# Attention and two MLP layers on one Trainium2 core: where the second batch's k, v and the fifth tile's q land, and when the later k means are taken

## Chip, core and metric

One core of a Trainium2 chip runs the whole program. The metric is the time of one execution on the device in microseconds (us), as the median of several runs. Times inside an execution come from one profiled run and are counted from the start of its span.

## What is computed

Three stages in float32, cut to what matters:

```python
# q, k, v: (8 batches, 8 heads, 576 tokens, 64)
k_p = k.reshape(B, H, 72, 8, D).mean(axis=3)      # means over 8 neighbouring tokens
v_p = v.reshape(B, H, 72, 8, D).mean(axis=3)
scores = scale * q @ k_p.T; scores -= max         # 576 x 72 per head
attn = exp(scores); attn /= sum + 1e-9
x = (attn @ v_p)          # as (4608 tokens, 512)
h = x @ w_in;  g = h - tanh(h);            x = g @ w_out     # layer 0, 512 -> 2048 -> 512
h = x @ w2_in; g = relu-like ((h+1)^2/4 between -1 and 1);   out = g @ w2_out
```

## The kernel before

The program is written engine by engine with explicit semaphores. The 4608 tokens are 36 tiles of 128 for attention, and 9 chunks of 512 tokens (four tiles) for layer 0. Each operand of the matmuls is split into a high and a low part (`x_hi`, `x_lo`, `wi_hi`, ...), and each product is the sum of three.

Layer 0 goes through 144 steps, 16 for each chunk; a step s has chunk n = s // 16 and slice f = s % 16 of the 2048 columns. `form_h(s)` is 12 matmuls into one bank (L633, L634, L638), `add_y` is 12 more (L652 to L654) that lag two steps behind. Two half steps make a step: even ones hold `form_h`, odd ones `add_y`. ScalarE takes tanh (L1054) and rounds g to its high part (L1060), VectorE subtracts tanh (L858) and forms the low part (L863).

Attention is laid into these half steps. `order` is one list of stages for all engines; each engine walks through it and executes its own part of each stage, in order. Tiles 0 to 3 are done ahead of half step 0. For a tile t from 4 on `base(t)` is its half step b0: scores (L579) and row maxima (L797, L801) at b0 + 1, normalisation at b0 + 2, the transposes of the probabilities P (L588) at b0 + 4, and P times v for a pair of tiles (`attend_pair`, L617) at b0 + 5. A batch has 4.5 tiles. The q of tile 4 is transposed by TensorE (L564); later q's are loaded in eight pieces (`load_q`, L455, two transfers each) and shuffled by VectorE (`shuffle_q`, L788) at b0 - 1.

The means: `pool_k` (L770) is one VectorE reduction per head, of 72 rows by 512. All eight are needed by `transpose_k` (L554), four transposes on TensorE, whose result ScalarE copies to `kT` (L991). For batch 1 the eight stand at half steps 0 to 6 and the transposes at 7. For the batches from the third on the first four stand at b0 - 3, the other four at b0 - 2, where b0 is the base of the batch's first tile, and the transposes at b0. Their target is `k_pool`, which is the first part of `prob0`, the tile that also holds the probabilities; so the first mean waits until the P of the tile before has been transposed. `pool_v` is three additions by GpSimd (L1222 to L1226) at b0 - 4 to b0 + 3.

The loads: SyncE (SP in the profile) issues all of them in the order of `order`. They land in `ring`, six buffers (five after `narrow_ring`, when the last is given to q pieces), taken in turn. `settle` gives each load a buffer and notes which count on which semaphore tells that the tenant before has been read; SyncE waits for that count ahead of the issue, and whatever is behind in its queue waits too. Exceptions are the first four k heads of batches 0 and 1 and the last four v heads of batch 1, which land in `y_buf`. That tile also holds the probabilities and P of tile 1, so the k heads of batch 1 wait for `s_pv` to reach 2:

```python
                if b == 1 and h < KC:
                    e.wait_ge(s_pv, 2)
```

The weights of layer 0 come through the same ring: `split_w_in(0, f)` and `split_w_out(0, f)` are read by ScalarE, which writes `wi_hi` and `wo_hi` (L1039, L1047), then by GpSimd (`wi_lo`, L1231) or VectorE (`wo_lo`, L852). Slice f of w_in is needed at step f of chunk 0, slice f of w_out two steps later. So the upper half of `wo_hi` and `wo_lo` and the last slice of `wi_hi` hold nothing for some 90 us.

After step 143 layer 1 is computed with seven products per group (L688 to L691) in place of eight, and then the output (L714 to L718). It begins at about 860 us.

Of the kernel before, what the change touches and what calls it, by code (L numbers as in the profile page):

```python
# [6 lines left out]
P = 128  # L7


def build(nc, q, k, v, w1_in, w1_out, w2_in, w2_out, x2_scratch, out):  # L10
# [3 lines left out]
    AX = mybir.AxisListType  # L14

    B, H, S, D = q.shape
# [30 lines left out]
    with ctx:  # L47
# [3 lines left out]
        def sem(name):  # L51
            return ctx.enter_context(nc.semaphore(name))
# [8 lines left out]
        def put(name, at, shape, dt=f32):  # L61
# [14 lines left out]
        ident = put("ident", SMALL + 128, [P, P])  # L76
        half = put("half", SMALL + 640, [P, 2])

        y_flat = y_buf[:, :, :].rearrange("p m n -> p (m n)")
        pT = [pT0[:, :, :], y_buf[:, 0:2, :], act_buf[:, :, :]]  # L80
        pair_pT = y_flat.rearrange("p (h n) -> p h n", h=H)
        prob = [prob0[:, :, :],
                y_flat[:, 2 * NT:2 * NT + H * SP].rearrange("p (h s) -> p h s", h=H),
                kT[:, 1, :, :, :].rearrange("p m i s -> p (m i) s")]
        k_pool = prob[0].rearrange("p h s -> p (h s)")[0:SP, 0:H * D]

# [20 lines left out]


        loaded = [sem(f"loaded{i}") for i in range(RING + KC)]
        stored = [sem(f"stored{i}") for i in range(4)]
        stored_last = [sem(f"stored_last{i}") for i in range(4)]
        s_half = sem("s_half")
# [52 lines left out]
        def set_of(t):  # L167
            return t % len(a_ps) if t < TPB else 0
# [24 lines left out]
        def at(slot, stage, *args):  # L193
            side.setdefault(slot, []).append((stage, args))
# [25 lines left out]
        for b in range(2, B):  # L220
            b0 = base(first_tile(b))
            for h in range(H):
                at(b0 - 3 + h // HH, "pool_k", b, h)
                at(b0 - 4 + h, "pool_v", b, h)
            at(b0, "transpose_k", b)
        W_AHEAD = 6
# [97 lines left out]
        q_landed = {}  # L324
        turn, size = 0, RING

        def settle(stage, args, consumed, transfers=1, spare=None):
            nonlocal turn
            i = turn if spare is None else RING + spare
            if spare is None:  # L330
                turn = (turn + 1) % size
            landed[i] += 16 * transfers
            place[stage, args] = (i, landed[i], tenant[i])
            tenant[i] = consumed

        for stage, args in order + [("split_w_out", (1, f)) for f in (FC - 2, FC - 1)]:
            if stage == "pool_k":
                b, h = args
                settle(stage, args, (s_kp, b * H + h + 1), spare=h if b < 2 and h < KC else None)
            elif stage == "pool_v":  # L340
                b, h = args
                by = "vector" if args in V_BY_VECTOR else "gpsimd"
                v_count[by] += 1
                v_seq[args] = (by, v_count[by])
                v_ready[b] = dict(v_count)
                settle(stage, args, (s_vp[by], v_count[by]), spare=h - KC if b == 1 and h >= KC else None)
            elif stage == "transpose_q":
                settle(stage, args, (s_qT_ps, args[0] + 1), transfers=len(tile_halves(args[0])))
            elif stage == "split_w_in":
                settle(stage, args, (s_wi_lo, args[0] * FC + args[1] + 1))  # L350
            elif stage == "split_w_out":
                layer, f = args
                settle(stage, args, (s_wo_lo, layer * FC + f + 1), spare=f % 2 - RING if layer else None)
            elif stage == "narrow_ring":
                q_buf_free = tenant[Q_BUF]
                size, turn = Q_BUF, turn % Q_BUF
            elif stage == "load_q":
                landed[Q_BUF] += 32
                q_landed[args[0]] = landed[Q_BUF]

        def buffer_of(i):
            return ring[:, i, :] if i < RING else y_buf[:, i - RING, :]
# [57 lines left out]
        def sync_program(e):  # L420
            def free(i, consumed):
                if consumed:
                    e.wait_ge(*consumed)
                return buffer_of(i)

            def pool_k(b, h):
                i, _, consumed = place["pool_k", (b, h)]
                buf = free(i, consumed)
                if b == 1 and h < KC:
                    e.wait_ge(s_pv, 2)  # L430
                e.dma_start(buf[0:SP, :], k[b, h, :, :].rearrange("(p j) d -> p (j d)", j=POOL)).then_inc(loaded[i], 16)

            def pool_v(b, h):
                i, _, consumed = place["pool_v", (b, h)]
                buf = free(i, consumed)
                e.dma_start(buf[0:SP, :], v[b, h, :, :].rearrange("(p j) d -> p (j d)", j=POOL)).then_inc(loaded[i], 16)

            def transpose_q(t):
                i, _, consumed = place["transpose_q", (t,)]
                buf = free(i, consumed)  # L440
                for b, row, tok, n in tile_halves(t):
                    e.dma_start(buf[row:row + n, :].rearrange("p (h d) -> p h d", h=H),
                                q[b, :, tok:tok + n, :].rearrange("h s d -> s h d")).then_inc(loaded[i], 16)

            def load_q(t, piece):
                a, i = divmod(piece, 2)
# [61 lines left out]
            part = {"pool_k": pool_k, "pool_v": pool_v, "transpose_q": transpose_q, "load_q": load_q, "split_w_in": split_w_in,  # L508
                    "split_w_out": split_w_out, "narrow_ring": narrow_ring, "load_w_raw": load_w_raw,
                    "load_x_raw": load_x_raw}  # L510
            for stage, args in order:
                if stage in part:
                    part[stage](*args)
            for i in range(R7):
# [25 lines left out]
        def tensor_program(e):  # L540
# [5 lines left out]
            def transpose_k(b):  # L546
                bank = a_ps[0][:, 1, :]
                e.wait_ge(s_kp, (b + 1) * H)
                if b > 0:
                    e.wait_ge(s_pT[1], k_after(b))  # L550
                    if b > 1 and k_after(b) % 2 == 0:
                        e.wait_ge(s_x_lo, k_after(b))
                for m in range(PAIRS):
                    i = e.transpose(bank[:, m * SP:(m + 1) * SP], k_pool[:, m * P:(m + 1) * P], ident[0:SP, 0:SP])  # L554
                i.then_inc(s_kT_ps, 1)

            def transpose_q(t):
                slot, count, _ = place["transpose_q", (t,)]
                buf, bank = buffer_of(slot), a_ps[set_of(t)][:, 0, :]
                e.wait_ge(loaded[slot], count)  # L560
                if before(t):
                    e.wait_ge(s_x_lo, before(t))
                for m in range(PAIRS):
                    i = e.transpose(bank[:, m * P:(m + 1) * P], buf[:, m * P:(m + 1) * P], ident[:, :])  # L564
                i.then_inc(s_qT_ps, 1)
# [195 lines left out]

        def vector_program(e):
            def pool_k(b, h):
                slot, count, _ = place["pool_k", (b, h)]
                buf = buffer_of(slot)
                e.wait_ge(loaded[slot], count)
                if b and h == 0:
                    e.wait_ge(s_pT_ps, 2 * k_after(b))
                src = buf[0:SP, :].rearrange("p (j d) -> p d j", j=POOL)
                e.reduce_sum(k_pool[:, h * D:(h + 1) * D], src, AX.X).then_inc(s_kp, 1)  # L770

            def pool_v(b, h):
                if (b, h) not in V_BY_VECTOR:
# [207 lines left out]
        def scalar_program(e):  # L981
# [230 lines left out]
        def gpsimd_program(e):  # L1212
            def pool_v(b, h):
                by, n = v_seq[b, h]
                if by != "gpsimd":
                    return
                slot, count, _ = place["pool_v", (b, h)]
                buf, dst = buffer_of(slot), v_pool[:, b % 2, h * D:(h + 1) * D]
                e.wait_ge(loaded[slot], count)
# [145 lines left out]
```

## Time and profile before

| | |
|---|---|
| median of 3 runs | 1726.28 us (1725.78 to 1726.66) |
| the profiled execution | 1728.76 us |
| its span, first to last instruction | 1727.0 us |
| TensorE (PE) busy | 1684.2 us, 98% |
| VectorE (DVE) busy | 995.5 us, 58% |
| ScalarE (ACT) busy | 564.8 us, 33% |
| GpSimd (POOL) busy | 338.8 us, 20% |
| mean granted TensorE clock | 0.992 of full |
| DMA | 163.00 MB, 94 GB/s on average |

A row of the trace gives a start, a duration, the engine, the line of the program, the operation, out<-in by the names of tiles, and how many instructions were merged into it (x4). In brackets stands how long the engine had been idle before it and what released it. A matmul's own duration (0.39 us) is longer than the distance between two (0.23 us), since they are pipelined. The granted clock is 1.00 at 2.4 GHz and 0.5 at 1.2 GHz; in a slice it is the mean.

### The profile page before, as it was taken

The numbers are of one execution on the slowest core, as the hardware profiler recorded it, in microseconds if no ns is written. First come the engines' busy times: TensorE is split into PE (matmuls) and PEld (weight loads), VectorE is DVE, ScalarE is ACT, GpSimd is POOL, SyncE is SP. The second block draws the span as 40 slices with busy tenths as digits, with TensorE's granted clock in tenths as the row PEclk, the third lists the DMA queues.
The fourth block names the chain that finished last, engine by engine and source line by source line (L and its number), as shares of the span: only waits on it lengthen the run. The fifth ranks groups of instructions, "written<-read, shape, count | busy, mean of one in ns | idle before, by whom it ended". The sixth has DMA issues, their size and how long they took to land.

```text
span 1727.0 us, 22750 instructions
## 1 busy us (share of the span) xinstructions
PE 1684.2 (98%) x8376; PEld 1433.7 (83%) x8376; DVE 995.5 (58%) x1572; ACT 564.8 (33%) x1039; POOL 338.8 (20%) x413
## 2 busy tenths in 40 slices
PE   8999999999999999999999999999999999999999
PEld 6787887887878878788888887888888888888988
DVE  8555446446364464544344778657657657657654
ACT  3342222222222222222234444333333334333332
POOL 5411103002030030210033665202202202202000
PEclk9999999999999999999999999999999999999999
DMA  5432112022121121210223644544543543544541
GB/s 158 117 87 72 27 30 72 9 56 49 31 67 24 27 62 37 62 38 13 74 67 99 225 153 128 185 119 112 177 122 110 183 123 110 183 122 114 150 118 65
DMA packets 166766, 163.00 MB, mean 94 GB/s; under 512 B 86080, under 2 KB 102464, under 8 KB 166656
## 3 DMA queue, kind: packets, MB, share of 16 engines
q1 hardware_dynamic: 161136, 143.46, 29.9%
q0 software_dynamic: 5520, 18.09, 2.8%
q8 instruction: 67, 1.10, 0.3%
q14 instruction: 43, 0.35, 0.1%
HBM read 127.93 MB, written 33.55 MB: 94 GB/s over the span
## 4 chain that ended last, share of the span: by engine, by line
PE 87%; DVE 7%; issue 2%; DMA 1%; ACT 1%; SPq 0%; POOL 0%; DVEq 0%; ACTq 0%
PE y_banks L652 7%; PE h_ps L633 7%; PE h_ps L634 7%; PE y_banks L654 7%; PE y_banks L653 7%; PE h_ps L638 7%; PE h_ps L688 6%; PE h_ps L691 6%; PE h_ps L689 6%; PE y_banks L716 5%; PE y_banks L718 5%; PE y_banks L714 5%; DVE prob L770 2%; PE a_banks L716 2%; PE a_banks L718 2%
## 5 line engine op out<-in xcount | busy, mean ns | idle before, releaser
L858 DVE TENSOR_TENSOR act_buf<-h_ps,act_buf 128x512 f32<-128x512 f32 x144 | 99.3, 690 | 361.3 <-ACT act_buf L1054 361.3
L688 PE MATMUL h_ps<-c_hi,w_ring 128*128 128x384 f32 x672 | 227.7, 339 | 17.0 <-DVE u L901 6.3
L1054 ACT ACTIVATE act_buf<-h_ps 128x512 f32<-128x512 f32 x144 | 86.0, 597 | 450.6 <-PE h_ps L638 450.4
L652 PE MATMUL y_banks<-g_hi,wo_hi 128*128 128x512 f32 x576 | 230.3, 400 | 0.0
L633 PE MATMUL h_ps<-x_hi,wi_hi 128*128 128x512 f32 x576 | 230.1, 399 | 0.0
L689 PE MATMUL h_ps<-c_hi,w_ring 128*128 128x384 f32 x672 | 226.9, 338 | 0.0
L634 PE MATMUL h_ps<-x_hi,wi_lo 128*128 128x512 f32 x576 | 226.3, 393 | 0.0
L654 PE MATMUL y_banks<-g_hi,wo_lo 128*128 128x512 f32 x576 | 225.7, 392 | 0.0
L653 PE MATMUL y_banks<-g_lo,wo_hi 128*128 128x512 f32 x576 | 225.6, 392 | 0.0
L925 DVE SCALAR_TENSOR_TENSOR r<-r 128x384 f32<-128x384 f32 x192 | 137.5, 716 | 118.8 <-ACT r L1119 118.5
L691 PE MATMUL h_ps<-c_lo,w_ring 128*128 128x384 f32 x672 | 172.5, 337 | 0.0
L1128 ACT ACTIVATE g_hi<-r 128x384 fp32r<-128x384 f32 x192 | 100.7, 524 | 209.0 <-DVE r L927 209.0
L688 PEld LDWEIGHTS h_ps<-c_hi,w_ring 128*128 128x128 f32 x672 | 126.2, 188 | 38.7 <-issue 25.3
L638 PE MATMUL h_ps<-x_lo,wi_hi 128*128 128x512 f32 x576 | 154.2, 390 | 0.0
L718 PE MATMUL y_banks<-wo_lo,g_hi 128*128 128x512 f32 x384 | 152.1, 396 | 0.0
L714 PE MATMUL y_banks<-wo_hi,g_hi 128*128 128x512 f32 x384 | 151.7, 395 | 0.0
L716 PE MATMUL y_banks<-wo_hi,g_lo 128*128 128x512 f32 x384 | 151.7, 395 | 0.0
L689 PEld LDWEIGHTS h_ps<-c_hi,w_ring 128*128 128x128 f32 x672 | 126.2, 188 | 11.0
L1119 ACT ACTIVATE r<-h,half 128x384 f32<-128x384 f32 x144 | 88.6, 615 | 132.6 <-DVE h L909 120.1
L652 PEld LDWEIGHTS y_banks<-g_hi,wo_hi 128*128 128x128 f32 x576 | 108.7, 189 | 25.7 <-issue 4.5
L633 PEld LDWEIGHTS h_ps<-x_hi,wi_hi 128*128 128x128 f32 x576 | 109.3, 190 | 22.9 <-issue 1.1
L654 PEld LDWEIGHTS y_banks<-g_hi,wo_lo 128*128 128x128 f32 x576 | 108.7, 189 | 23.3
(146 smaller groups left out, 2729.7 us busy)
## 6 DMA issues: line engine op xcount, KB each, us to landing
w_ring<-w_sums SPq DMA_DIRECT2D x280, 256.0 KB, 2.7
w_sums<-w_ring SPq DMA_DIRECT2D x56, 256.0 KB, 2.0
x_raw<-x_scratch SPq DMA_DIRECT2D x6, 1536.0 KB, 8.4
ring<-in_v SPq DMA_DIRECT2D x60, 144.0 KB
ring<-in_moe_w_out SPq DMA_DIRECT2D x32, 256.0 KB
x_scratch<-y_buf POOLq DMA_DIRECT2D x32, 256.0 KB, 2.7
ring<-in_k SPq DMA_DIRECT2D x56, 144.0 KB
ring<-in_q SPq DMA_DIRECT2D x496, 16.0 KB
```

What stands on the lines that cost most here:

```text
L633: e.matmul(bank, wi_hi[:, f, c, :], x_hi[:, n % 2, c, :], start=c == 0, stop=False)
L634: e.matmul(bank, wi_lo[:, f, c, :], x_hi[:, n % 2, c, :], start=False, stop=False)
L638: i = e.matmul(bank, wi_hi[:, f, c, :], x_lo[:, n % 2, c, :], start=False, stop=c == KC - 1)
L652: e.matmul(y_ps[m], wo_hi[:, f, part], hi, start=first, stop=False)
L653: e.matmul(y_ps[m], wo_hi[:, f, part], lo, start=False, stop=False)
L654: i = e.matmul(y_ps[m], wo_lo[:, f, part], hi, start=False, stop=last)
L688: e.matmul(bank, w[:, 0, c, :], c_hi[:, r, c, :], start=opens and c == 0, stop=False, skip_group_check=True)
L689: e.matmul(bank, w[:, 1, c, :], c_hi[:, r, c, :], start=False, stop=False, skip_group_check=True)
L691: done = e.matmul(bank, w[:, 0, c, :], c_lo[:, r, c, :], start=False, stop=c == 1, skip_group_check=True)
L714: e.matmul(bank, hi, wo_hi[:, f, :], start=opens, stop=False)
L716: e.matmul(bank, lo, wo_hi[:, f, :], start=False, stop=False)
L718: done = e.matmul(bank, hi, wo_lo[:, f, :], start=False, stop=closes)
```

## The change

Batch 1's k and v land in tiles of their own, `k_wait` and `v_wait`, which lie in the upper halves of `wo_hi` and `wo_lo`, and the q of tile 4 in `q_wait`, in the last slice of `wi_hi`. Each of the three kinds has one semaphore. The 18 transfers are issued without a wait, behind the load of w_out(0, 2), and no longer take turns in the ring, so the loads after them get other buffers. SyncE's queue gets an order of its own: loads are sorted by the place in `order` at which the tenant before is read (`starts`); all else keeps its place. ScalarE waits before it writes slices 8 to 15 of `wo_hi` (all k and v means of batch 1) and slice 15 of `wi_hi` (tile 4's transposes).

From batch 2 on `k_pool` lies in `pT0[0:SP, 1, :]`, a half of the first tile of P that is only used for tiles 0 to 3, and the means stand at b0 - 10 to b0 - 3, one in each half step. The first waits for `s_pv` to reach 4 and a count of `s_kT`.

```diff
+        k_wait, v_wait = (put(n, WO + i * 32768 + FC // 2 * 2048, [P, H, NT]) for i, n in enumerate(("k_wait", "v_wait")))
+        q_wait = put("q_wait", WI + (FC - 1) * 2048, [P, NT])
...
-        k_pool = prob[0].rearrange("p h s -> p (h s)")[0:SP, 0:H * D]
+        k_pool = [prob[0].rearrange("p h s -> p (h s)")[0:SP, 0:H * D]] * 2 + [pT0[0:SP, 1, :]] * (B - 2)
...
+        waiting = {"k": sem("waiting_k"), "v": sem("waiting_v"), "q": sem("waiting_q")}
...
-                at(b0 - 3 + h // HH, "pool_k", b, h)
+                at(b0 - 10 + h, "pool_k", b, h)
                 at(b0 - 4 + h, "pool_v", b, h)
...
+        starts, last_read = {}, [-1] * (RING + KC)
...
+            starts[stage, args] = last_read[i]
+            last_read[i] = now
...
+        WAITED = [("pool_k", (1, h)) for h in range(H)] + [("transpose_q", (TPB,))] + [("pool_v", (1, h)) for h in range(H)]
+        for now, (stage, args) in enumerate(order + [("split_w_out", (1, f)) for f in (FC - 2, FC - 1)]):
+            starts[stage, args] = now
+            if stage == "pool_k" and args[0] == 1:
+                pass
...
+        staged_from = max(starts[FIRST] for FIRST in [("split_w_out", (0, 2)), ("split_w_in", (0, 5))])
+        starts.update((load, staged_from + 0.5) for load in WAITED)
+        sync_order = sorted(order, key=lambda item: starts[item])
...
             def pool_k(b, h):
+                if b == 1:
+                    e.dma_start(k_raw(b, h)[0:SP, :], k[b, h, :, :].rearrange("(p j) d -> p (j d)", j=POOL)).then_inc(
+                        waiting["k"], 16)
+                    return
                 i, _, consumed = place["pool_k", (b, h)]
                 buf = free(i, consumed)
-                if b == 1 and h < KC:
-                    e.wait_ge(s_pv, 2)
...
-            for stage, args in order:
+            for stage, args in sync_order:
...
         def vector_program(e):
             def pool_k(b, h):
-                slot, count, _ = place["pool_k", (b, h)]
-                buf = buffer_of(slot)
-                e.wait_ge(loaded[slot], count)
-                if b and h == 0:
+                buf = k_raw(b, h)
+                e.wait_ge(*k_landed(b, h))
+                if b == 1 and h == 0:
                     e.wait_ge(s_pT_ps, 2 * k_after(b))
+                elif b >= 2 and h == 0:
+                    e.wait_ge(s_pv, TPB)
+                    e.wait_ge(s_kT, b)
...
             def split_w_in(layer, f):
+                if layer == 0 and f == FC - 1:
+                    e.wait_ge(s_qT_ps, TPB + 1)
...
             def split_w_out(layer, f):
+                if layer == 0 and f >= FC // 2:
+                    e.wait_ge(s_kp, 2 * H)
+                    e.wait_ge(s_vp["gpsimd"], v_ready[1]["gpsimd"])
```

The loads of v and q, TensorE's transposes and GpSimd's additions read their buffers through functions like `k_raw` and wait for all transfers of a kind (`k_landed`: 16 for each of the 8 heads).

## Rows read from the trace of the kernel before

**Rows 1.** View of waits, TensorE: line, releaser, us in total, times, longest.

```profile
PE a_banks L554 <- DVE prob L770: 11.0, 7, 2.6
PE a_banks L564 <- DMA ring<-in_q: 6.7, 2, 3.5
```

**Rows 2.** View of windows: busy us (x instructions) per engine, PEclk, DMA share, GB/s.

```profile
10.00:20.00 10.00, 8.58 (x51) 7.57 (x50) 7.08 (x10) 3.85 (x7) 6.58 (x13) 0.71 0.81 211
...
50.00:60.00 10.00, 5.93 (x25) 4.63 (x24) 4.41 (x7) 4.08 (x8) 6.15 (x11) 0.83 0.69 143
60.00:70.00 10.00, 10.00 (x48) 7.64 (x47) 3.56 (x5) 2.96 (x5) 3.29 (x5) 0.83 0.41 97
...
170.00:180.00 10.00, 7.42 (x34) 5.96 (x33) 6.41 (x10) 1.92 (x4) 2.61 (x4) 0.83 0.20 48
...
720.00:730.00 10.00, 7.85 (x31) 5.90 (x29) 6.32 (x8) 1.93 (x4) 3.43 (x6) 0.83 0.29 91
```

**Rows 3.** Timeline of SyncE's queue, 28 to 75 us.

```profile
29.72 0.34 SPq L466 DMA_DIRECT2D ring<-in_moe_w_out  x1
...
39.47 1.13 SPq L431 DMA_DIRECT2D y_buf<-in_k  x3
...
51.09 1.38 SPq L442 DMA_DIRECT2D ring<-in_q  x2
...
59.23 2.70 SPq L455 DMA_DIRECT2D ring<-in_q  x6
...
66.88 1.86 SPq L455 DMA_DIRECT2D ring<-in_q  x4
```

**Rows 4.** The chain that ended last, 51 to 83 us: start, us, what.

```profile
51.84 5.57 DMA ring<-in_q
...
58.57 0.43 PE y_banks L652
...
74.05 0.23 PE y_banks L652
...
82.26 0.98 PE a_banks L579 x8
```

**Rows 5.** Timeline of TensorE at the fifth tile.

```profile
53.48 0.47 PE L554 MATMUL a_banks<-ident,prob 72*128 72x72 f32 x4 [0.56 <-DVE prob L770]
57.45 1.12 PE L564 MATMUL a_banks<-ident,ring 128*128 128x128 f32 x4 [3.51 <-DMA ring<-in_q]
```

**Rows 6.** Timelines of VectorE, then of ScalarE (last row), 42 to 53 us.

```profile
42.03 1.08 DVE L770 TENSOR_REDUCE prob<-y_buf 72x64 f32<-72x512 f32 x1 [0.95 <-DMA y_buf<-in_k]
...
49.40 0.67 DVE L863 TENSOR_TENSOR g_lo<-act_buf,g_hi 128x512 fp32r<-128x512 f32 x1
...
51.36 0.69 DVE L852 TENSOR_TENSOR wo_lo<-ring,wo_hi 128x512 fp32r<-128x512 f32 x1 [0.30 <-ACT wo_hi L1047]
52.39 1.03 DVE L770 TENSOR_REDUCE prob<-ring 72x64 f32<-72x512 f32 x1 [0.34 <-DMA ring<-in_k]
...
42.08 0.60 ACT L1054 ACTIVATE act_buf<-h_ps 128x512 f32<-128x512 f32 x1 [2.84 <-PE h_ps L638]
```

**Rows 7.** Timelines of VectorE and of GpSimd at 69 us.

```profile
69.02 1.23 DVE L863 TENSOR_TENSOR g_lo<-act_buf,g_hi 128x512 fp32r<-128x512 f32 x1
...
68.96 0.73 POOL L1222 TENSOR_TENSOR y_buf<-y_buf 72x256 f32<-72x256 f32 x1
```

**Rows 8.** Timeline of VectorE, 140 to 190 us.

```profile
144.73 0.69 DVE L858 TENSOR_TENSOR act_buf<-h_ps,act_buf 128x512 f32<-128x512 f32 x1 [4.15 <-ACT act_buf L1054]
...
150.17 0.69 DVE L858 TENSOR_TENSOR act_buf<-h_ps,act_buf 128x512 f32<-128x512 f32 x1 [3.53 <-ACT act_buf L1054]
...
156.65 0.69 DVE L858 TENSOR_TENSOR act_buf<-h_ps,act_buf 128x512 f32<-128x512 f32 x1 [1.86 <-ACT act_buf L1054]
...
162.09 0.69 DVE L858 TENSOR_TENSOR act_buf<-h_ps,act_buf 128x512 f32<-128x512 f32 x1 [2.17 <-ACT act_buf L1054]
...
169.19 3.84 DVE L770 TENSOR_REDUCE prob<-ring 72x64 f32<-72x512 f32 x4 [1.29 <-DMA ring<-in_k]
```

More of the change, by code:

```diff
@@ L334, in settle @@
             tenant[i] = consumed
-        for stage, args in order + [("split_w_out", (1, f)) for f in (FC - 2, FC - 1)]:
-            if stage == "pool_k":
+        WAITED = [("pool_k", (1, h)) for h in range(H)] + [("transpose_q", (TPB,))] + [("pool_v", (1, h)) for h in range(H)]
[3 more added lines that the diff above has]
+                pass
+            elif stage == "pool_k":
                 b, h = args
@@ L345, in build @@
                 v_ready[b] = dict(v_count)
-                settle(stage, args, (s_vp[by], v_count[by]), spare=h - KC if b == 1 and h >= KC else None)
-            elif stage == "transpose_q":
+                if b != 1:
+                    settle(stage, args, (s_vp[by], v_count[by]))
+            elif stage == "transpose_q" and args[0] < TPB:
                 settle(stage, args, (s_qT_ps, args[0] + 1), transfers=len(tile_halves(args[0])))
@@ L359, in build, with k_raw, k_landed, v_raw @@
                 q_landed[args[0]] = landed[Q_BUF]
+        staged_from = max(starts[FIRST] for FIRST in [("split_w_out", (0, 2)), ("split_w_in", (0, 5))])
+        starts.update((load, staged_from + 0.5) for load in WAITED)
+        sync_order = sorted(order, key=lambda item: starts[item])
+        def k_raw(b, h):
+            return k_wait[:, h, :] if b == 1 else buffer_of(place["pool_k", (b, h)][0])
+        def k_landed(b, h):
+            return (waiting["k"], 16 * H) if b == 1 else (loaded[place["pool_k", (b, h)][0]], place["pool_k", (b, h)][1])
+        def v_raw(b, h):
+            return v_wait[:, h, :] if b == 1 else buffer_of(place["pool_v", (b, h)][0])
+        def v_landed(b, h):
+            return (waiting["v"], 16 * H) if b == 1 else (loaded[place["pool_v", (b, h)][0]], place["pool_v", (b, h)][1])
+        def q_raw(t):
+            return q_wait[:, :] if t == TPB else buffer_of(place["transpose_q", (t,)][0])
+        def q_raw_landed(t):
+            parts = len(tile_halves(t))
+            return (waiting["q"], 16 * parts) if t == TPB else (loaded[place["transpose_q", (t,)][0]], place["transpose_q", (t,)][1])
         def buffer_of(i):
@@ L426, in pool_k @@
             def pool_k(b, h):
+                if b == 1:
+                    e.dma_start(k_raw(b, h)[0:SP, :], k[b, h, :, :].rearrange("(p j) d -> p (j d)", j=POOL)).then_inc(
+                        waiting["k"], 16)
+                    return
                 i, _, consumed = place["pool_k", (b, h)]
                 buf = free(i, consumed)
-                if b == 1 and h < KC:
-                    e.wait_ge(s_pv, 2)
                 e.dma_start(buf[0:SP, :], k[b, h, :, :].rearrange("(p j) d -> p (j d)", j=POOL)).then_inc(loaded[i], 16)
             def pool_v(b, h):
+                if b == 1:
+                    e.dma_start(v_raw(b, h)[0:SP, :], v[b, h, :, :].rearrange("(p j) d -> p (j d)", j=POOL)).then_inc(
+                        waiting["v"], 16)
+                    return
                 i, _, consumed = place["pool_v", (b, h)]
@@ L438, in transpose_q @@
             def transpose_q(t):
-                i, _, consumed = place["transpose_q", (t,)]
-                buf = free(i, consumed)
+                if t < TPB:
+                    i, _, consumed = place["transpose_q", (t,)]
+                    free(i, consumed)
+                landed_at = q_raw_landed(t)[0]
                 for b, row, tok, n in tile_halves(t):
-                    e.dma_start(buf[row:row + n, :].rearrange("p (h d) -> p h d", h=H),
-                                q[b, :, tok:tok + n, :].rearrange("h s d -> s h d")).then_inc(loaded[i], 16)
+                    e.dma_start(q_raw(t)[row:row + n, :].rearrange("p (h d) -> p h d", h=H),
+                                q[b, :, tok:tok + n, :].rearrange("h s d -> s h d")).then_inc(landed_at, 16)
             def load_q(t, piece):
@@ L553, in transpose_k @@
                 for m in range(PAIRS):
-                    i = e.transpose(bank[:, m * SP:(m + 1) * SP], k_pool[:, m * P:(m + 1) * P], ident[0:SP, 0:SP])
+                    i = e.transpose(bank[:, m * SP:(m + 1) * SP], k_pool[b][:, m * P:(m + 1) * P], ident[0:SP, 0:SP])
                 i.then_inc(s_kT_ps, 1)
             def transpose_q(t):
-                slot, count, _ = place["transpose_q", (t,)]
-                buf, bank = buffer_of(slot), a_ps[set_of(t)][:, 0, :]
-                e.wait_ge(loaded[slot], count)
+                buf, bank = q_raw(t), a_ps[set_of(t)][:, 0, :]
+                e.wait_ge(*q_raw_landed(t))
                 if before(t):
@@ L763, in pool_k @@
             def pool_k(b, h):
-                slot, count, _ = place["pool_k", (b, h)]
-                buf = buffer_of(slot)
-                e.wait_ge(loaded[slot], count)
-                if b and h == 0:
+                buf = k_raw(b, h)
+                e.wait_ge(*k_landed(b, h))
+                if b == 1 and h == 0:
                     e.wait_ge(s_pT_ps, 2 * k_after(b))
+                elif b >= 2 and h == 0:
+                    e.wait_ge(s_pv, TPB)
+                    e.wait_ge(s_kT_ps, b)
                 src = buf[0:SP, :].rearrange("p (j d) -> p d j", j=POOL)
-                e.reduce_sum(k_pool[:, h * D:(h + 1) * D], src, AX.X).then_inc(s_kp, 1)
+                e.reduce_sum(k_pool[b][:, h * D:(h + 1) * D], src, AX.X).then_inc(s_kp, 1)
             def pool_v(b, h):
@@ L1216, in pool_v @@
                     return
-                slot, count, _ = place["pool_v", (b, h)]
-                buf, dst = buffer_of(slot), v_pool[:, b % 2, h * D:(h + 1) * D]
-                e.wait_ge(loaded[slot], count)
+                buf, dst = v_raw(b, h), v_pool[:, b % 2, h * D:(h + 1) * D]
+                e.wait_ge(*v_landed(b, h))
                 if b >= 2 and h == 0:
```

## The prediction, made before the changed kernel was run

> **What bounds the kernel now.** I read the page first: TensorE is busy for 98% of the span. So time can only come from the few microseconds in which it stands still, and from stretches in which its clock is halved. The view of waits names the first [rows 1]: 11.0 us in seven waits of the k transposes (L554) for VectorE's k means (L770), and 6.7 us in two waits of the q transposes (L564) for a load of q. The second layer has waits of its own, which no line of the change touches. The windows name the second [rows 2]: the granted clock is 0.83 in the slices 50 to 60, 60 to 70, 170 to 180 and 720 to 730 us, that is, part of each slice ran at 1.2 GHz instead of 2.4. In three of the four TensorE also stood still (busy 5.93, 7.42 and 7.85 of 10 us), and the fourth follows one of them. At full clock one 512-column matmul takes 0.23 us, at the lower 0.43 [rows 4].
>
> **Part 1, the second batch's loads and the fifth tile's q.** Before, they go through the ring, or through y_buf behind a wait for attention (s_pv). SyncE issues the k of head 1 only at 39.47 and the q of tile 4 at 51.09 us [rows 3], because each waits for the reader of its buffer, and everything behind it in the queue waits too. TensorE was at the k transposes early enough to idle 0.56 us, and then 3.51 us for q [rows 5].
> After, 16 loads of 144 KB and two halves of one q tile (256 KB) are issued right behind w_out(0,2), which goes out at 29.72 us [rows 3], without any wait. Issue: 14 instructions ahead of q at about 0.41 us each (1.13 us for the three at 39.47 [rows 3] gives 0.38, and there is some time between two) put q's issue at about 35.5 us, all 18 end near 37.5 us. Data: 16 x 0.144 + 0.256 = 2.6 MB; the slice from 10 to 20 us moved 211 GB/s under a dense queue of such loads [rows 2], so 12 us, landed by about 43 us; at the 140 GB/s of the slice 50 to 60, 18 us, so 49 us. TensorE asks for q at about 53.4 us. Even the slow end is in time. The loads of w_in and w_out that stood ahead are still ahead; the next ones (w_out(0,3), w_in(0,6)) leave near 38 us. The price of the issue block on SyncE is therefore nothing: its cover is that no load behind it is read before w_out(0,3)'s split, which stood at 51.36 us and even with everything early cannot come before its half step, about 50 us [rows 6].
> The k transposes then depend on VectorE's own work. Three losses on its chain of work go. The first tanh is ready at 42.08 + 0.60 = 42.68 us, but its subtraction waited for a k mean that began at 42.03, after 0.95 us of waiting for its load, and took 1.08: to 43.11, so 0.41 us. The gaps of 0.30 and 0.34 us before the rows at 51.36 and 52.39 wait for loads, directly or through ScalarE [rows 6]. The last mean ended at 53.42; minus 1.05 that is 52.4 us, and TensorE asks at 53.48 - 0.56 = 52.9 us [rows 5]. So both idles go, 0.56 + 3.51 = 4.1 us, with only 0.5 us in hand.
> With them should go the low clock that follows them. It holds 0.17 of two slices of 10 us [rows 2], 3.4 us of work lost at most; the twelve add_y matmuls alone paid 12 x 0.20 = 2.4 us [rows 4]. I take 3.0, as some of the slow stretch lay under the idle.
> New waits: ScalarE's w_out splits of chunks 8 to 15 wait for the k and v means of batch 1, its w_in split 15 for tile 4's transposes. Queued behind them are its tanh and g roundings, and behind those VectorE and TensorE. But the first such split stands at half step 15 and the last mean at half step 9 (GpSimd), three steps of 24 matmuls at 0.23 us or 16 us apart, so I cost them at nothing; without that room it would be the lateness of the v means, one for one.
> **The neighbour.** GpSimd's v sums no longer wait for loads, so they run densely beside VectorE from 43 us. The row at 69.02 shows a g_lo subtraction of 1.23 us that started with a v sum at 68.96 [rows 7], against 0.67 for the one at 49.40 [rows 6]. Bounds: no hit, 0, or three hits (w_out(0,3) and two g_lo subtractions) of 0.6 us, 1.8 less the 0.5 in hand, 1.3 us of new idle. I take 0.4, nearer the lower end, because the 0.67 at 49.40 was itself beside v sums and undisturbed. The Trainium skill, "SBUF — State Buffer", section "SBUF: two separate sides", says that a VectorE instruction with two SBUF inputs and a GpSimd instruction exclude each other for the whole instruction. The row at 69.02 agrees. By that rule the upper end, 1.3 us, would be the term rather than 0.4, and the sum 0.9 us less.
>
> **Part 2, the later k means.** Each batch from the third has eight means of about 1.0 us (3.84 for four [rows 8]). They stood four and four in two neighbouring half steps just before the transposes that need them, since k_pool lay in the probabilities' tile and had to wait for the tile before. Six of the seven L554 waits are these: 11.0 - 0.56 = 10.4 us, the longest 2.6 [rows 1], which is the 2.58 us missing from the slice 170 to 180 [rows 2], with a load waited for as well (1.29 us before 169.19 [rows 8]). After, one mean stands in each of the eight half steps from b0 - 10 to b0 - 3, into the idle half of the P tile. The work is the same 48 means; what matters is whether each finds a gap. For batch 2 these are the half steps of about 140 to 163 us, and VectorE's gaps there are 4.15, 3.53, 1.86 and 2.17 us [rows 8], 11.7 us for 8 us of means. The tightest place is two means between the normalisation and the next subtraction, 2.0 us into a gap of 2.17. A mean that overran by a few tenths would delay a subtraction whose result TensorE needs only two matmul groups later (about 5 us), so it costs nothing. The last mean is done two half steps ahead of the transposes. So all 10.4 us go.
> **The loads** of these k are sorted by the time at which their buffer was last read, and the ring holds five; each is therefore issued about five readings, over 10 us, ahead. Moved past them are the q pieces, two transfers each at 0.45 us (2.70 for six [rows 3]): a wait for a free buffer now stands in front of some. That buffer is released several half steps ahead of the shuffle that needs the q, so nothing.
> The low clock at 170 to 180 and at 720 to 730 goes with the idles of 2.58 and 2.15 us in them [rows 2]. 0.17 x 10 = 1.7 us each is the most; part lay under the idle, so 1.5 each, 3.0.
>
> **Sum.** 4.1 + 3.0 - 0.4 + 10.4 + 3.0 = 20.1 us. The profiled execution took 1728.76 us with a span of 1727.0; it becomes 1708.7. The median of the runs shown, 1726.28, lies 2.5 us lower, so 1706.2 us. The cost of the unknowns: -1.3 to +0.4 for the neighbour, -1 to +0.8 for the clock; and the second layer has clock losses of its own whose place may move, one way or the other, 1.7 us each. Own range 1703 to 1709.
>
> **Rivals.**
> *The startup wait only moves* (0.13). The next load that is late is tile 5's q. Its pieces need tile 4's q transposes, and the last are queued behind loads that wait for weight splits of half steps 8 and 9. Before, they were all issued by 66.88 + 1.86 = 68.7 us and used by scores at 82.26 [rows 3, 4], 13.5 us later. After, TensorE is 7 us earlier, while the last pieces wait until about 65 us, issue until 67.3 and need up to 5.6 us like tile 4's (5.57 from 51.84 [rows 4]); scores come at 75.3. 2 us in hand, less 0.7 for the shuffle. If that fails by 2 to 3 us and the clock falls with it, 3 more: 5.5 us lost, 1711.7 us. For it: the thin margin. Against it: only two of TensorE's waits are for q at all [rows 1], the first tile's and the fifth's.
> *The later means bring their own stall* (0.09): the means do not find the gaps, so the row maxima, normalisation or g_lo of the tile before the batch come late and TensorE stands at another line. Then part 2 gives nothing: 1706.2 + 13.4 = 1719.6 us. The gaps in [rows 8] speak against it. That the later k means are still read too late because their P half is not free is in this case; it is read last by the fourth tile, long before.
> *Queue blocking, slower than before* (0.03): SyncE, now waiting for ring buffers ahead of q pieces, delivers one q tile late in each of the batches 2 to 7. Price from the fifth tile's rows: 3.5 us of idle and 1.5 of low clock, six times 5.0 = 30 us, against 20.1 gained: 1736.1 us. It decides only when a free buffer comes within some 4 us of the shuffle; the gains are gone from 3.4 us per batch on. The ring's order speaks against it.
> *It does not do what it says* (0.03): the bulk of loads delays w_in(0,5) or w_out(0,2) and the gain in the chunks is offset; within 0.2% of before, about 1726 us.
>
> **How the numbers follow.** 0.72 for the forecast, and 0.13, 0.09, 0.03, 0.03. A measurement of this kernel can tell about 0.2% (3.5 us) from no change. The first three cases are faster: 0.94; same 0.03; slower 0.03. The range takes in the forecast's own and reaches the first rival, 1702 to 1713 us, 0.85 of the chance less the tails.
>
> **What would show it.** L554 and L564 gone from TensorE's waits (or under 1 us); the k means as eight single rows with gaps before each batch; granted clock 1.00 in the windows from 50 to 850 us; scores of tile 4 about 7 us earlier, the change to the second layer about 20 us earlier. Wrong if a new TensorE wait over 1 us stands at L579, L588, L652 or their successors, if VectorE waits for in_k, or if the k transposes of batch 1 still idle.

## The result, and the profile after

| | before | after |
|---|---|---|
| median of 6 runs | 1726.47 us (1722.99 to 1729.87) | 1712.83 us (1709.13 to 1714.97) |
| the profiled execution | 1728.76 us | 1711.95 us |
| its span | 1727.0 us | 1710.2 us |
| ratio of the runs | | 0.9925, 95% interval 0.9909 to 0.9941 |

The change makes the kernel faster, by 13 us (10 to 16), where 20 were forecast. (One correction to the change as quoted above: the second wait ahead of the later means is on `s_kT_ps`, the count of TensorE's k transposes, not on `s_kT`.)

TensorE's waits after, in the same view as [rows 1]:

```profile
PE h_ps L733 <- DVE h L966: 8.2, 10, 1.1
PE h_ps L733 <- DVE u L948: 6.0, 6, 2.2
PE h_ps L733 <- DVE h L961: 5.1, 8, 0.9
PE a_banks L609 <- DMA ring<-in_q: 3.4, 1, 3.4
PE h_ps L683 <- DVE x_lo L885: 2.5, 1, 2.5
```

The k transposes (now L600) are gone from the list: the 11.0 us of [rows 1] are zero. The q transposes (L609) keep one wait, the first tile's, and have lost the fifth's. The first three rows lie in the second layer. New is the last: 2.5 us at L683, the low-part matmuls of the very first `form_h`, for `x_lo`. No step of the prediction has this wait. The windows after:

```profile
40.00:50.00 10.00, 7.54 (x26) 5.72 (x25) 6.68 (x9) 1.70 (x3) 3.30 (x7) 0.83 0.82 205
50.00:60.00 10.00, 10.00 (x51) 8.31 (x50) 8.04 (x11) 5.05 (x11) 9.45 (x12) 1.00 0.14 34
60.00:70.00 10.00, 9.98 (x55) 7.65 (x53) 6.89 (x10) 3.43 (x7) 6.70 (x10) 1.00 0.37 93
170.00:180.00 10.00, 10.00 (x50) 8.34 (x50) 5.90 (x10) 2.92 (x5) 1.75 (x4) 1.00 0.34 79
700.00:710.00 10.00, 10.00 (x53) 8.31 (x52) 5.59 (x8) 2.89 (x6) 6.18 (x12) 1.00 0.43 125
```

Against [rows 2], the slices 50 to 70 and 170 to 180 us now have a granted clock of 1.00, as has 700 to 710, where the last batch's k transposes now stand; but the slice 40 to 50 has 0.83, and TensorE is busy for 7.54 of its 10 us. So the idles there are gone, and one idle and one stretch at 1.2 GHz stand at an earlier place. Who is late there is seen on VectorE:

```profile
36.66 1.41 DVE L899 TENSOR_TENSOR wo_lo<-ring,wo_hi 128x512 fp32r<-128x512 f32 x2
41.67 1.01 DVE L817 TENSOR_REDUCE prob<-k_wait 72x64 f32<-72x512 f32 x1 [3.60 <-DMA k_wait<-in_k]
42.60 0.68 DVE L885 TENSOR_TENSOR x_lo<-a_banks,x_hi 128x512 fp32r<-128x512 f32 x1
```

VectorE stood for 3.60 us ahead of the first k mean of batch 1, for its load, and the subtraction that makes `x_lo` of tile 3 is behind that mean in its queue. The loads, in SyncE's queue:

```profile
29.40 0.33 SPq L512 DMA_DIRECT2D ring<-in_moe_w_out  x1
29.77 0.40 SPq L466 DMA_DIRECT2D k_wait<-in_k  x1
...
31.03 2.02 SPq L466 DMA_DIRECT2D k_wait<-in_k  x5
...
34.33 0.38 SPq L466 DMA_DIRECT2D k_wait<-in_k  x1
...
35.62 1.38 SPq L488 DMA_DIRECT2D q_wait<-in_q  x2
37.04 1.21 SPq L475 DMA_DIRECT2D v_wait<-in_v  x2
38.30 0.35 SPq L512 DMA_DIRECT2D ring<-in_moe_w_out  x1
```

The load of head 0 left at 29.77 us, the last of the eight k at 34.33. All eight count on one semaphore, and every k mean waits for all of them (`16 * H`). Before, the first mean waited for its own load only. And TensorE:

```profile
43.33 1.88 PE L683 MATMUL h_ps<-x_lo,wi_hi 128*128 128x512 f32 x4 [2.46 <-DVE x_lo L885]
...
56.88 0.42 PE L600 MATMUL a_banks<-ident,prob 72*128 72x72 f32 x4
57.13 0.60 PE L609 MATMUL a_banks<-ident,q_wait 128*128 128x128 f32 x4
60.39 1.20 PE L624 MATMUL a_banks<-kT,pT 128*64 128x144 f32 x16
```

The fifth tile's q is transposed without a wait at 57.13 us; before, that was at 57.45 [rows 5]. By then nearly all that the earlier q gains had been lost again, in the wait ahead of the row at 43.33 and in the slow matmuls behind it.

Where the time went can be read from three marks in each profiled execution: the first matmul of `form_h`, tile 4's scores, and the first product of the second layer.

| us | start to `form_h`(0) | to tile 4's scores | to the second layer | to the end |
|---|---|---|---|---|
| before | 39.0 | 24.6 | 876.0 | 787.4 |
| after | 38.8 | 21.6 | 861.6 | 788.2 |
| gained | 0.2 | 3.0 | 14.4 | -0.8 |

The sum is 16.8 us, as the spans say. The timed runs say 13 because the profiled execution of before was 2.3 us above the median of its kernel, that of after 0.9 us below.

### The profile page after: what moved, and what is told of

Read it like the earlier page. It is cut to its first block, busy times and chain, and to the rows that moved or that the text cites. A ratio compares the mean times of both kernels' runs of the same rounds, so it can differ in the third digit from the quotient of the medians.

```text
span 1710.2 us, 22756 instructions
## 1 busy us (share of the span) xinstructions
PE 1675.4 (98%) x8376; PEld 1426.6 (83%) x8376; DVE 995.4 (58%) x1572; ACT 565.3 (33%) x1039; POOL 332.2 (19%) x413
## 4 chain that ended last, share of the span: by engine, by line
PE 89%; DVE 5%; issue 3%; ACT 1%; DMA 1%; SPq 0%; POOL 0%; ACTq 0%
PE y_banks L697 8%; PE h_ps L678 8%; PE h_ps L683 8%; PE h_ps L679 8%; PE y_banks L699 8%; PE y_banks L698 8%; PE h_ps L733 6%; PE h_ps L734 6%; PE h_ps L736 6%; PE y_banks L761 5%; PE y_banks L759 5%; PE y_banks L763 4%; DVE r L972 2%; PE a_banks L763 2%; PE a_banks L761 2%
## 5 line engine op out<-in xcount | busy, mean ns | idle before, releaser
L972 DVE SCALAR_TENSOR_TENSOR r<-r 128x384 f32<-128x384 f32 x192 | 133.8, 697 | 121.5 <-ACT r L1171 121.3
L683 PE MATMUL h_ps<-x_lo,wi_hi 128*128 128x512 f32 x576 | 155.0, 391 | 2.5 <-DVE x_lo L885 2.5
L734 PEld LDWEIGHTS h_ps<-c_hi,w_ring 128*128 128x128 f32 x672 | 126.2, 188 | 10.9
L683 PEld LDWEIGHTS h_ps<-x_lo,wi_hi 128*128 128x128 f32 x576 | 108.3, 188 | 26.0 <-DVE x_lo L885 2.9
```

The source lines that it names most:

```text
L683: i = e.matmul(bank, wi_hi[:, f, c, :], x_lo[:, n % 2, c, :], start=False, stop=c == KC - 1)
L734: e.matmul(bank, w[:, 1, c, :], c_hi[:, r, c, :], start=False, stop=False, skip_group_check=True)
```

## The experiments

Nine kernels, two of them twice, and the changed kernel once more, in three series, each with runs of the kernel before on the same chip. Runs of one kernel differ by several us, and the profiled executions show two sources: the second layer took 785.1 to 790.6 us with the same code, and the wait at `form_h`(0) was 2.5 us in one execution of the changed kernel and 5.5 in another. The first mark, the start of `form_h`(0), lay at 37.7 to 39.6 us. So ratios with their intervals are used for the worth of a kernel, and the marks for the place.

| kernel | ratio to before (95%) | `form_h`(0) to tile 4's scores | to the second layer |
|---|---|---|---|
| changed, first and again | 0.9925 (0.9909 to 0.9941), 0.9910 (0.9895 to 0.9926) | 21.6, 24.6 | 861.6, 861.6 |
| a semaphore for each k head, twice | 0.9875 (0.9857 to 0.9893), 0.9869 (0.9848 to 0.9889) | 17.3, 17.3 | 861.3, 861.3 |
| k loads first | 0.9874 (0.9859 to 0.9890) | 18.1 | 861.3 |
| both of these | 0.9893 (0.9878 to 0.9908) | 17.3 | 861.3 |
| idle filled, twice | 0.9878 (0.9862 to 0.9894), 0.9895 (0.9879 to 0.9912) | 20.9, 23.5 | 861.7, 861.7 |
| first mean behind `x_lo` | 0.9902 (0.9883 to 0.9920) | 24.4 | 861.6 |
| loads alone | 1.0006 (0.9995 to 1.0017) | 22.3 | 878.4 |
| loads alone, a semaphore for each k head | 0.9972 (0.9960 to 0.9983) | 17.3 | 878.1 |
| later means alone | 0.9915 (0.9898 to 0.9931) | 22.9 | 861.4 |
| plain order of the queue | 0.9925 (0.9912 to 0.9938) | 20.8 | 862.5 |

**A semaphore for each k head.**

```diff
-        waiting = {"k": sem("waiting_k"), ...}
+        waiting_k = [sem(f"waiting_k{h}") for h in range(H)]
...
-            return (waiting["k"], 16 * H) if b == 1 else ...
+            return (waiting_k[h], 16) if b == 1 else ...
```

> Theory: the new stall at L683 (2.5 us for x_lo, then a stretch at 1.2 GHz) exists because the eight k loads of batch 1 share one semaphore, so that VectorE's first mean waits for all eight, 3.6 us, in front of the subtraction that forms x_lo of tile 3. With a semaphore for each head the first mean waits for its own load alone: idle at the x_lo wait under 0.3 us, granted clock 1.00 from 40 to 60 us, and 3.5 to 4 us less than the changed kernel (2.5 idle and 1.3 of clock). Rival: the 18 transfers share the DMA engines, so that the first k lands hardly before the last; then the first mean still waits over 2 us and less than 1 us is gained.

VectorE's timeline of this kernel, the first, the last two k means and what lies between the first and `x_lo`:

```profile
38.19 1.07 DVE L818 TENSOR_REDUCE prob<-k_wait 72x64 f32<-72x512 f32 x1
39.18 0.67 DVE L886 TENSOR_TENSOR x_lo<-a_banks,x_hi 128x512 fp32r<-128x512 f32 x1
...
49.78 1.07 DVE L818 TENSOR_REDUCE prob<-k_wait 72x64 f32<-72x512 f32 x1
...
51.37 1.07 DVE L818 TENSOR_REDUCE prob<-k_wait 72x64 f32<-72x512 f32 x1
```

and its windows:

```profile
40.00:50.00 10.00, 10.00 (x45) 8.27 (x44) 9.10 (x13) 3.93 (x7) 1.71 (x2) 1.00 0.94 228
50.00:60.00 10.00, 10.00 (x60) 8.08 (x59) 6.49 (x8) 4.01 (x9) 9.30 (x15) 1.00 0.11 32
```

The mean starts at 38.19 with no wait, `x_lo` at 39.18, and TensorE is busy for all 20 us at full clock. The rival, that the shared engines deliver the first k no earlier than the last, is out. The last mean ends at 51.37 + 1.07 = 52.4 us, which is the very time that the prediction worked out for VectorE's chain, and the transposes, which begin at 52.73, do not wait. The gain is larger than the 3.5 to 4 us expected: repeated on one chip with the changed kernel,

> The changed kernel once more, on the same chip as the next three, since the effects at issue (1 to 4 us) are as large as the spread between its runs (1709.1 to 1715.0). Theory: 0.992 to 0.993 of the kernel before; the spread comes from the second layer, whose length in the profiles so far is 785.1 to 790.6 us for identical code there, while the stretch from tile 4's scores to the second layer is 861.2 to 862.5 us in all kernels with the spread means. Rival: the earlier ratio was an unlucky chip, and it is 0.988 here like the kernels with an earlier first mean.

> The per-head semaphore in the changed kernel again. Theory: 0.9875 to 0.9895 of before, and 3 to 6 us less than the changed kernel on the same chip. Rival: under 2 us less.

the medians were 1713.93 and 1706.69 us. The changed kernel's repeat shows why, in its waits from 36 to 64 us:

```profile
DVE prob L817 <- DMA k_wait<-in_k: 6.6, 1, 6.6
...
PE h_ps L683 <- DVE x_lo L885: 5.5, 1, 5.5
```

Here VectorE waited for 6.6 us and TensorE for 5.5. The wait varies: over the profiled executions with the shared semaphore and v among the k loads that of the mean was 3.6, 4.4, 4.5, 4.5, 5.5, 5.6 and 6.6 us. The profile of after shown above is the mildest of them. Two things differ: in the repeat VectorE came to the mean at 37.1 us, 1.0 earlier than in the profile of after, and the eighth k was there at 43.7 us, 2.0 later. The expectation for the repeat of the changed kernel missed a little on its ratio (0.9910, where 0.992 to 0.993 was written), and put the whole spread on the second layer; part of it is this wait.

**The k loads issued ahead of v and q**, with the shared semaphore.

```diff
-        starts.update((load, staged_from + 0.5) for load in WAITED)
+        starts.update((load, staged_from + (0.4 if load[0] == "pool_k" else 0.5)) for load in WAITED)
```

> Same semaphore for all eight k, but the eight are issued ahead of v and q. Theory (the first mean needs all eight): they are issued by 33 us, 1.2 MB at 150 to 200 GB/s have landed at 37 to 39 us instead of 41.7, the wait of the first mean falls from 3.6 to under 1 us, and most of the 3.8 us is gained. Rival (shared engines and latency set it): the wait falls by less than half and the clock still drops.

```profile
39.67 1.06 DVE L817 TENSOR_REDUCE prob<-k_wait 72x64 f32<-72x512 f32 x1 [1.58 <-DMA k_wait<-in_k]
```

This row of VectorE's timeline shows the first mean's wait down to 1.58 us, not quite under 1 as expected, and TensorE's idle at L683 to 0.5 us; the ratio is that of the first experiment. That the stall comes from waiting for all eight is therefore shown from two sides.

**Both together.**

> A semaphore for each of batch 1's k heads and the k loads issued ahead of v and q. Theory: no wait at x_lo, full clock from 40 us to the second layer, and 4 us less than the changed kernel, about 1708 to 1709 us. Rival: VectorE's chain is then the limit at batch 1's k transposes (0.5 us in hand), a wait of 0.5 us or more stands there, and only 3 us are gained.

Its median is 1709.34 us. Its profiled execution has the same 17.3 us up to tile 4's scores as the semaphores alone, its ratio (0.9893) lies in or beside their intervals, so nothing is added: with a semaphore for each head the order of the loads no longer matters. The rival's wait at the k transposes does not appear.

**The idle filled.** 22 matmuls that compute nothing that is read, between the high and the low part of the first `form_h`:

```diff
+                if s == 0:
+                    warm(22)
                 if f == 0:
                     e.wait_ge(s_x_lo, x_pieces(n))
```

> 22 idle-filling matmuls between the high and the low part of the first form_h, about 2.4 us, where TensorE waits for x_lo. They compute nothing that is read. Theory: the low clock from 43.3 to 46.7 us follows from the idle; filled, it stays at 2.4 GHz, and 1.3 us are gained while the wait itself stays. Rival: it falls for another reason (the transposes and small matmuls before), then nothing is gained and the time is that of the changed kernel within 0.3 us.

> 22 filling matmuls again. By the profile they bring only 0.9 us up to the second layer (the clock's 1.7 less some overrun), yet the timed runs were some 5 us faster than the changed kernel on another chip. Theory of the clock alone: 1 to 2 us less than the changed kernel here. Rival (the later start pattern shifts the second layer into a better phase): 4 us or more again.

In the first execution the fill covered most of the wait (TensorE's timeline):

```profile
40.42 2.58 PE L589 MATMUL h_ps<-ident 128*128 128x256 bf16 x22
43.91 1.19 PE L685 MATMUL h_ps<-x_lo,wi_hi 128*128 128x512 f32 x4 [0.92 <-DVE x_lo L887]
```

and the clock of the slice 40 to 50 stayed at 1.00. In the second the wait was longer:

```profile
39.67 2.58 PE L589 MATMUL h_ps<-ident 128*128 128x256 bf16 x22
44.15 1.62 PE L685 MATMUL h_ps<-x_lo,wi_hi 128*128 128x512 f32 x4 [1.90 <-DVE x_lo L887]
```

1.90 us of idle were left, and the slice 40 to 50 has 0.83. This fits the theory that the low clock follows from the idle, but two executions do not show it, for in the run with the plain order of the queue (below) an idle of 3.2 us stood at the same place and the clock stayed at 1.00. Over all profiled executions the clock fell here in five, with 1.9 to 5.5 us of idle at the first three `form_h`, and stayed at 1.00 in those with 0.9, 0.5 or none and in that with 3.2. What filling is worth by itself stays unsettled. In the first series the interval of the ratio (0.9862 to 0.9894) ends just below both of the changed kernel's, and 1.3 us were expected; in the second it was 1710.87 us against 1713.93 for the changed kernel on the same chip, between what the theory (1 to 2 us) and the rival (4 or more) gave, with overlapping intervals of the ratios.

**The first mean behind `x_lo`**, semaphore shared.

```diff
-        then("pool_k", 1, 0)
         then("attend", 3)
+        then("pool_k", 1, 0)
```

> The first k mean of batch 1 stands behind the x_lo subtraction of tile 3 instead of ahead of it; the semaphore is still the shared one. Theory: the wait for x_lo goes, but VectorE still begins its means at 41.7 us, about 3 us later than planned, so its chain reaches g_lo of step 0 and the k transposes late: TensorE idles 1 to 3 us at the first add_y or at the transposes instead, and 1 to 3 us are gained. Rival (only the place in the queue mattered): all of the 3.8 us is gained.

TensorE's and then VectorE's timeline:

```profile
48.36 0.77 PE L678 MATMUL h_ps<-x_hi,wi_hi 128*128 128x512 f32 x1 [4.09 <-DVE act_buf L905]
```

```profile
44.59 1.01 DVE L817 TENSOR_REDUCE prob<-k_wait 72x64 f32<-72x512 f32 x1 [5.62 <-DMA k_wait<-in_k]
```

The wait for `x_lo` is gone and 4.09 us of idle stand two steps later, at `form_h`(2), for VectorE's subtraction of step 0, which is queued behind the first two means. The expectation had the mechanism (the stall moves) but the wrong place and too small a size; in this execution, the slowest of its four, the mean waited for 5.62 us. Against the changed kernel no gain is shown (0.9902, with an interval that overlaps both of its ratios). Moving the waiting instruction down the queue does not help while others in the queue need the engine.

**The parts alone.** First the loads, with the later means at b0 - 3 and b0 - 2 in the probabilities' tile as before:

> The changed kernel with the later k means back where they were (four and four at b0 - 3 and b0 - 2, in the probabilities' tile). Theory: the loads' part brings 3.2 us until tile 4's scores, nothing in the later chunks: the six waits at the k transposes are back with about 10 us, and low-clock slices behind some of them; about 4 us less than before. Rival: with loads sorted by free buffers the four and four means no longer wait for data, so the six waits shrink to under 5 us and the part brings 8 us or more.

```profile
PE a_banks L600 <- DVE prob L814: 10.9, 6, 2.6
...
PE h_ps L683 <- DVE x_lo L882: 3.4, 1, 3.4
```

In the view of waits the six waits of the k transposes are back in full, 10.9 us, so better sorted loads do not shorten them; the rival is out. But the 4 us expected are not there either: the ratio is 1.0006. This execution won 2.3 us up to tile 4's scores and lost 2.4 in the chunks, where the clock fell for longer after nearly the same idles (its windows):

```profile
40.00:50.00 10.00, 6.62 (x24) 5.04 (x23) 6.23 (x8) 1.09 (x2) 1.94 (x4) 0.83 0.95 233
270.00:280.00 10.00, 7.63 (x35) 5.54 (x33) 5.14 (x8) 1.92 (x4) 7.14 (x14) 0.66 0.45 122
...
620.00:630.00 10.00, 7.60 (x34) 5.96 (x33) 6.25 (x9) 1.93 (x4) 7.17 (x13) 0.83 0.46 128
```

Its six waits are 0.5 us longer than those of before. Its two slow slices miss 0.34 and 0.17 of full clock, where before had 0.17 twice [rows 2]: 0.17 of 10 us more, an estimated 1.7 us.

With a semaphore for each head the same part is worth something:

> Loads alone (later means as before), but with a semaphore for each k head. Theory: what the shared semaphore took is the whole worth of the loads' part; with it gone, form_h(0) to tile 4's scores takes 17.3 us as against 22.3 in the run of the loads alone and 24.6 before, and 4 to 7 us are gained over the kernel before (ratio 0.996 to 0.9975). Rival: nothing measurable is gained in the time, since what is won at the start is lost later in low-clock stretches at the six k waits.

0.9972, that is 4.8 us (2.9 to 6.9), less than the 7.3 us that the marks show up to tile 4's scores. In the profiled execution 2.1 us were again lost in the chunks, whose six waits (10.7 us) stayed.

Then the later means alone, in the kernel before:

> The kernel before with the later k means alone moved and spread; SyncE's order and batch 1's loads as before. Theory: the six waits go, 10.4 us and some 3 of clock, the startup waits (0.56, 3.5 and their clock) stay: 13 to 14 us less than before, near the changed kernel. Rival: without the sorted order the loads come late for the earlier means, VectorE waits for in_k over 1 us per batch and TensorE gets other waits: 8 us or less.

```profile
PE h_ps L688 <- DVE h L922: 7.5, 9, 1.1
PE a_banks L564 <- DMA ring<-in_q: 6.9, 2, 3.4
```

No wait at the k transposes of the later batches is left, and the ratio is 0.9915, 14.7 us (11.9 to 17.6): all that the whole change brings. The means need neither the sorted queue nor the earlier loads. The same is seen from the other side, with the 18 loads moved but the queue otherwise in the order of the stages:

```diff
+        starts.update((item, now) for now, item in enumerate(order))
+        staged_from = max(starts[FIRST] for FIRST in [("split_w_out", (0, 2)), ("split_w_in", (0, 5))])
         starts.update((load, staged_from + 0.5) for load in WAITED)
```

> The changed kernel with SyncE's queue in the plain order of the stages, only the 18 moved loads issued early. Theory: the sort brings nothing of its own in the chunks; within 1 us of the changed kernel. Rival: weight loads queued behind q pieces come late in chunk 0 and cost 2 us or more.

0.9925 again; the sort brings nothing that can be measured. This execution also bears on the clock. Its wait at the first `form_h` and its window:

```profile
PE h_ps L685 <- DVE x_lo L887: 3.2, 1, 3.2
```

```profile
40.00:50.00 10.00, 6.81 (x30) 5.26 (x29) 6.78 (x10) 1.72 (x3) 0.74 (x1) 1.00 0.85 185
```

TensorE idled for 3.2 us, more than in the profile of after (2.5), and the slices from 40 to 70 us kept 1.00.

## Why the prediction was off

**Part 2 was right and a little small.** 10.4 us of idle and 3.0 of clock were forecast, 13.4; the stretch from tile 4's scores to the second layer fell by 14.4, and the means alone brought 14.7 in the timed runs. The two low-clock slices hold 3.4 us at most; where the rest of the 1.0 us came from was not traced. In the profile after the granted clock was 1.00 over the whole stretch from 50 to 850 us, as foretold. The means found their gaps. VectorE's timeline after, in the half steps that the prediction looked at [rows 8]:

```profile
147.28 0.69 DVE L905 TENSOR_TENSOR act_buf<-h_ps,act_buf 128x512 f32<-128x512 f32 x1 [1.61 <-ACT act_buf L1106]
148.49 1.06 DVE L817 TENSOR_REDUCE pT<-ring 72x64 f32<-72x512 f32 x1
...
152.11 1.08 DVE L817 TENSOR_REDUCE pT<-ring 72x64 f32<-72x512 f32 x1
...
156.86 2.02 DVE L817 TENSOR_REDUCE pT<-ring 72x64 f32<-72x512 f32 x2
159.20 0.69 DVE L905 TENSOR_TENSOR act_buf<-h_ps,act_buf 128x512 f32<-128x512 f32 x1 [0.32 <-ACT act_buf L1106]
```

The place called the tightest, two means before the next subtraction, has 2.02 us of means and still 0.32 us of idle after them.

**Part 1 failed, in the sentence that the price of the issue block "is therefore nothing".** The landing of the loads was estimated well (all by about 43 us, at the slow end 49): in the profile after the eighth k was there at 41.7 us, and up to some 3 us later in other executions, and the first v sum, which waits for all eight v, began at 46.4. But they were held against the time at which TensorE asks for q, 53.4 us. The first to ask is VectorE's first k mean, at 38.1 us, and it asks for all eight heads. "VectorE waits for in_k" was among the prediction's signs of being wrong, and it is what the profile shows. The semaphore for a whole kind was in the diff; I read it as bookkeeping. Ahead of `x_lo` and so of the first `form_h` this wait costs 2.5 us of idle in the mildest execution and 5.5 in another, each with a stretch at 1.2 GHz behind it; in the run with the plain order of the queue it is 3.2 us with none. Of the 6.7 us forecast for part 1 the profile shows 3.0, the timed runs of the loads alone none. With the semaphore split the profile shows 7.3, near the 7.1 of idles and clock in the sum, and the timed runs of the loads alone show 4.8 (2.9 to 6.9). So the rest of this part's sum held against the execution that it was made for.

**The neighbour's term** was not tested as it was meant. The prediction took 0.4 for v sums that run beside VectorE from 43 us. It put 1.3 as what would follow from the Trainium skill, "SBUF — State Buffer", section "SBUF: two separate sides", by which a VectorE instruction with two SBUF inputs and a GpSimd instruction exclude each other. But the eight v share a semaphore too, and in the run with a semaphore for each k head GpSimd's first sums began only here:

```profile
48.21 0.74 POOL L1274 TENSOR_TENSOR v_wait<-v_wait 72x256 f32<-72x256 f32 x1 [8.81 <-DMA v_wait<-in_v]
49.03 2.73 POOL L1276 TENSOR_TENSOR v_wait<-v_wait 72x128 f32<-72x128 f32 x1
```

So up to 48 us there was no neighbour. From there to 52.4 us VectorE's rows kept their usual lengths (the `g_lo` subtraction at 49.18 us took 0.68), while the second sum took 2.73 us where the next of its kind took 0.45: the one held up was GpSimd. The chain ended at 52.4 us, as worked out without the term, and TensorE did not wait. That the sums cost VectorE nothing if they start at 43 us is not shown. (The prediction's list of unknowns has -1.3 to +0.4 for this term; bounds of 0 and 1.3 around 0.4 give -0.9 to +0.4.) In the profile after too the most stretched rows are GpSimd's: the same kind of v sum took 0.74 us at 51.60 and 2.00 at 54.31. What stretched them was not tried.

```profile
51.60 0.74 POOL L1273 TENSOR_TENSOR v_wait<-v_wait 72x256 f32<-72x256 f32 x1
...
54.31 2.00 POOL L1273 TENSOR_TENSOR v_wait<-v_wait 72x256 f32<-72x256 f32 x1
```

**The base.** The sum was made against an execution that was 2.3 us slower than its kernel's median. In it the clock after the q wait stayed low for longer than in the run of the means alone, which had the same two idles (0.6 and 3.4 us) and took 22.9 us instead of 24.6 for the same stretch. Some 1.7 us of the forecast gain were thus this one execution's, and a median could not give them back.

**The rivals.** The first one, that the startup wait only moves, is what happened, but not with its mechanism: q of tile 5 is never late. It moved forward, to the first matmuls of the layer. That its 1711.7 us lies near the measured 1712.8 is luck. The means did find their gaps, and no q of a later batch was waited for.

## What to carry to other kernels

When loads are moved and bundled, look for the first reader of the bundle and for what it waits: one semaphore for eight transfers gives the first reader the last one's landing time, and all that is queued behind it on its engine pays. Ask for the earliest reader, not for the one whose wait is to be removed. Work that an engine did in a lump ahead of a deadline cost nothing here once it was spread over the gaps of earlier steps, and it needed only a place for its results; that part alone was the whole gain. The fastest kernels are the change with a semaphore for each k head, 1706.7 us in both of its series, 0.987 of before, and the change with the k loads issued first, 1707.2 us in its one series.

## What the runs showed of the hardware

Idles of about the same length were not followed by the same clock. Before, waits of 2.2 to 2.6 us stood ahead of four of the six later k transposes; behind the ones of 2.58 and 2.15 us the slices 170 to 180 and 720 to 730 had 0.83 [rows 2], behind the other two the clock stayed at 1.00. With the loads alone, 2.62 us near 170 us left it at 1.00, and 2.37 us near 272 us was followed by 0.66 in the slice 270 to 280. At the first `form_h` 1.90 us (the second run of the filled idle) was followed by 0.83 and 3.2 us (the plain order) by 1.00. By these slices one stretch more (0.17 of 10 us) costs about 1.7 us, an estimate, and that is as much as many an idle. And the same loads do not land after the same time in each execution: the eighth k was there 11.9 us after the first was issued in the profile after, 12.8 with the loads alone and 15.0 with the first mean behind `x_lo`.
